# First splits of two feed-forward layers placed in the part in front, with a later store wait and earlier first loads

## What was changed

VectorE's order gets four steps `head` and ScalarE's order one, all in turn 12 only: they split the first tokens and the gate weights of the first group into tiles that outlive the recurrence. The loads that they need are issued before turn 10 instead of before turn 12. The wait for the last stores of `x1` moves from the end of the recurrence into the sync engine's program of the gated layer, behind the weight loads. The gated layer's first product waits for the gate weights alone, and the value weights are awaited before the value product. At the end of the gated layer, in its last block, the first tokens and the first weight tile of the next layer are split, into tiles and into columns of `g_hi` that are no longer read; the second layer's `h_hi` and `h_lo` lie in `g_lo`. ScalarE's loop over the gated layer's last two blocks is written out.

```diff
-    mask_a.0 mask_a.1 scan.0 mask_a.2 mask_a.3 mask_a.4 mask_a.5 scale_y.2 lab.0 first.0 first.1 mask_r.0 mask_r.1
-    scan.1 decay.0 mask_r.2 scale_y.0 mask_r.3 next.0 scale_a.0 scale_kb.0 mask_r.4 mask_r.5 scale_y.1 next.1
+    mask_a.0 mask_a.1 scan.0 mask_a.2 mask_a.3 mask_a.4 mask_a.5 scale_y.2 lab.0 first.0 first.1 mask_r.0 mask_r.1 head.0
+    scan.1 decay.0 mask_r.2 scale_y.0 head.2 mask_r.3 head.1 next.0 scale_a.0 scale_kb.0 head.3 mask_r.4 mask_r.5 scale_y.1 next.1
...
-    dm.0 b.0 am.2 b.1 vu.0 u1.0 lab.5 low.0 vu.1 u1.1 b.2 kb.0 vu.2 u2.0 low.1 u1.2 state.0 y.0 state.1 kb.1
+    dm.0 b.0 am.2 b.1 vu.0 u1.0 lab.5 low.0 vu.1 u1.1 b.2 kb.0 vu.2 u2.0 low.1 u1.2 state.0 y.0 head.0 state.1 kb.1
...
+        if name == "head":
+            if turn == PAIRS:
+                yield name, 0, int(x)
+            continue
...
-            for k in range(PAIRS):
+            for k in range(PAIRS - 2):
                 turn(k)
-            sp.wait_ge(kbt_done, 2 * PAIRS)
-            sp.wait_ge(st_y[0], 16 * 5 * (PAIRS // 2 - 1))
-            sp.wait_ge(st_y[1], 16 * 5 * (PAIRS // 2 - 1))
+            sp.wait_ge(prod_done, 2 * PAIRS)
+            sp.wait_ge(ga_done, 6 * PAIRS)
+            sp.wait_ge(tr_done, TR_USE["kb", PAIRS - 1, 2] + 1)
+            sp.wait_ge(st_y[0], 16 * 5)
+            sp.wait_ge(st_y[1], 16 * 5)
             gated.load_x(sp, 0)
             gated.load_weights(sp, 0)
-            turn(PAIRS)
-            turn(PAIRS + 1)
-            sp.wait_ge(st_y[0], 16 * 5 * (PAIRS // 2))
-            sp.wait_ge(st_y[1], 16 * 5 * (PAIRS // 2))
+            for k in range(PAIRS - 2, PAIRS + 2):
+                turn(k)
...
+            def first_halves(part):
+
+                raw, hi, lo = gated.x_raw[0], x_hi[:, 0], x_lo[:, 0]
+                if part == 0:
+                    dve.wait_ge(gated.ld_x[0], 48)
+                    dve.wait_ge(b_done, 3 * PAIRS)
+                    copy(hi, raw).then_inc(gated.split, 1)
+                elif part == 1:
+                    dve.wait_ge(gated.split, 1)
+                    nc.vector.tensor_tensor(lo, raw[:, 0:2, :], hi[:, 0:2, :].bitcast(F32),
+                                            op=ALU.subtract).then_inc(gated.split, 1)
+                elif part == 2:
+                    dve.wait_ge(gated.split, 1)
+                    nc.vector.tensor_tensor(hi[64:128, 2, :], raw[64:128, 2, :], hi[64:128, 2, :].bitcast(F32),
+                                            op=ALU.subtract).then_inc(gated.split, 1)
+                else:
+                    dve.wait_ge(gated.wt_hi, 1)
+                    cols = slice(0, gated.PER * 128)
+                    nc.vector.tensor_tensor(g_lo[:, :, cols], gated.raw_in(0, 0), g_hi[:, :, cols].bitcast(F32),
+                                            op=ALU.subtract).then_inc(gated.wt_lo, 1)
...
+            def first_gate_weights():
+                act.wait_ge(gated.ld_wt[0][0], 48)
+                act.wait_ge(low_done, 3 * PAIRS)
+                act.wait_ge(lab_kept_p, len(LAB_POOL) * PAIRS)
+                copy(g_hi[:, :, 0:gated.PER * 128], gated.raw_in(0, 0)).then_inc(gated.wt_hi, 1)
...
+        self.first_hi, self.first_lo = (left[:, :, 384 * n:384 * n + 384].rearrange("p k (n f) -> p n k f", n=3)
+                                        for n in range(2))
+        self.split, self.wt_hi, self.wt_lo = (ctx.enter_context(nc.semaphore(n)) for n in ("m_split", "m_wt_hi", "m_wt_lo"))
...
+            for n in range(2):
+                sp.wait_ge(inputs.st_y[n], 16 * 5 * (PAIRS // 2))
...
                 if isinstance(i, int) and i == 0:
-                    pe.wait_ge(wt_lo, 3 * (m // PER) + 2)
+                    pe.wait_ge(wt_lo, 3 * (m // PER) + 1)
                 pe.wait_ge(gate_done, since(i * M1 + (m - 1)))
                 cols = slice(128 * m, 128 * (m + 1))
                 products(nc, p_gate[m % 2][:, :], g_hi, g_lo, x_hi[:, b], x_lo[:, b], cols)
+                if isinstance(i, int) and i == 0:
+                    pe.wait_ge(wt_lo, 3 * (m // PER) + 2)
...
+                    if k == 0 and j == 0:
+                        continue
...
+            def next_first_hi():
+                act.wait_ge(next_weights.ld_in[0], 9 * 16)
+                act.wait_ge(gv_done, (BLOCKS - 1) * M1 + 6)
+                nc.scalar.activation(next_weights.first_hi, next_weights.raw_in[:, 0],
+                                     ACT.Copy).then_inc(next_weights.wt_hi, 1)
...
+                    if last and m == 6:
+                        next_first_hi()
...
-            with act.Fori(1, BLOCKS // 2) as two:
+            with act.Fori(1, BLOCKS // 2 - 1) as two:
                 i = two * 2
                 run_block(i, 0)
                 run_block(i + 1, 1)
+            run_block(BLOCKS - 2, 0)
+            run_block(BLOCKS - 1, 1, True)
...
-
-            split_x(0, 0)
+                    if m == 4 and not split_next:
+                        next_split()
+                    if m == 8 and not split_next:
+                        next_first_lo()
+
+            def next_split():
+                def ready():
+                    dve.wait_ge(gv_done, (BLOCKS - 1) * M1)
+                    dve.wait_ge(fold_done, 3)
+                    dve.wait_ge(x2_done, 1)
+                layer_inputs(nc, dve, ready, x2[:, 0], x_hi[:, 0], x_lo[:, 0], next_weights.split, 0)
+
+            def next_first_lo():
+                dve.wait_ge(next_weights.wt_hi, 1)
+                dve.wait_ge(gv_done, (BLOCKS - 1) * M1 + 6)
+                nc.vector.tensor_tensor(next_weights.first_lo, next_weights.raw_in[:, 0],
+                                        next_weights.first_hi.bitcast(F32), op=ALU.subtract).then_inc(next_weights.wt_lo, 1)
...
+        h_hi, h_lo = (left[:, n, 0:2 * TOK].rearrange("p (b t) -> p b t", b=2) for n in range(2))
...
-                    products(nc, bank_of(b, m, n)[:, :], w_hi[:, n], w_lo[:, n], x_hi[:, b], x_lo[:, b], cols).then_inc(p_done, 1)
+                    of_hi, of_lo = (w_hi, w_lo) if m else (weights.first_hi, weights.first_lo)
+                    products(nc, bank_of(b, m, n)[:, :], of_hi[:, n], of_lo[:, n], x_hi[:, b], x_lo[:, b], cols).then_inc(p_done, 1)
...
-                act.wait_ge(ld_in[at], 9 * loads)
-                nc.scalar.activation(w_hi[:, :, :, cols], raw_in[:, at], ACT.Copy).then_inc(wt_hi, 1)
+                if m:
+                    act.wait_ge(ld_in[at], 9 * loads)
+                    nc.scalar.activation(w_hi[:, :, :, cols], raw_in[:, at], ACT.Copy).then_inc(wt_hi, 1)
...
-            split_x(0, 0)
...
-        recurrence(nc, w_in, a_in, kb_in, r_in, rm_in, v_in, x1, gated)
+
+        with ExitStack() as early:
+            a_t = early.enter_context(nc.sbuf_tensor("a_t", [E3, 5, SLOTS, PT], F32))
+            a_m = early.enter_context(nc.sbuf_tensor("a_m", [E3, 2, 4, 3 * PT], F32))
+            ak = early.enter_context(nc.sbuf_tensor("ak", [128, 4, 2, 16, PT], F32))
+        x_hi = ctx.enter_context(nc.sbuf_tensor("x_hi", [128, 2, KT, TOK], F32R))
+        x_lo = ctx.enter_context(nc.sbuf_tensor("x_lo", [128, 2, 2, TOK], F32R))
+        g_hi, g_lo = (ctx.enter_context(nc.sbuf_tensor(n, [128, KT, F1], F32R)) for n in ("g_hi", "g_lo"))
+        y_t = ctx.enter_context(nc.sbuf_tensor("y_t", [E3, 2, SLOTS, PT], F32))
+        recurrence(nc, w_in, a_in, kb_in, r_in, rm_in, v_in, x1, gated, a_t, a_m, ak, x_hi, x_lo, g_hi, g_lo, y_t)
```

More of the change, by code:

```diff
@@ L157, in bc, with recurrence @@
     return ap.broadcast_to(shape)
-def recurrence(nc, w_in, a_in, kb_in, r_in, rm_in, v_in, x1_out, gated):
+def recurrence(nc, w_in, a_in, kb_in, r_in, rm_in, v_in, x1_out, gated, a_t, a_m, ak, x_hi, x_lo, g_hi, g_lo, y_t):
     ctx = ExitStack()
@@ L182, in recurrence @@
         kb_t = gated.lent_w[0:E3, :].rearrange("e (n s x) -> e n s x", n=2, s=SLOTS)
-        a_t = sb("a_t", [E3, 5, SLOTS, PT])
-        a_m = sb("a_m", [E3, 2, 4, 3 * PT])
         r_t = sb("r_t", [E3, 2, SLOTS, PT])
@@ L189, in recurrence @@
         vu_rows = sb("vu_rows", [128, 3, 2, ROWS])
-        ak = sb("ak", [128, 4, 2, 16, PT])
         gr_m = sb("gr_m", [128, 2, 6, PT])
@@ L200, in recurrence @@
         y_rows = sb("y_rows", [128, 2, 2 * E3])
-        y_t = sb("y_t", [E3, 2, SLOTS, PT])
         bank = [ctx.enter_context(nc.psum_tensor(f"bank{n}", [128, 512], F32)) for n in range(8)]
@@ L208, in recurrence @@
         ld_v = [sem(f"ld_v{x}") for x in range(3)]
-        ld_w, ld_kb, ld_r, ld_rm, st_y = ([sem(f"{n}{x}") for x in range(2)]
-                                          for n in ("ld_w", "ld_kb", "ld_r", "ld_rm", "st_y"))
+        ld_w, ld_kb, ld_r, ld_rm = ([sem(f"{n}{x}") for x in range(2)] for n in ("ld_w", "ld_kb", "ld_r", "ld_rm"))
+        st_y = gated.st_y
         consts = sem("consts")
@@ L811, in scale_y @@
                                         op=ALU.mult).then_inc(yt_kept, 1)
+            def first_halves(part):
[17 more added lines that the diff above has]
```

(59 more changed lines are left out.)

## The program it belongs to

```python
for t in range(S):
    y[:, :, t] = np.einsum('bhd,bhde->bhe', rt, state)
    Sa = np.einsum('bhde,bhe->bhd', state, at)
    state_decay = state * wt[:, :, None, :] - np.einsum('bhd,bhe->bhde', Sa, bt)
    state = state_decay + np.einsum('bhd,bhe->bhde', vt, kt)
...
x = y.transpose(0, 2, 1, 3).reshape(3072, 320)
gate = 1.0 / (1.0 + np.exp(-(x @ w_gate)))          # w_gate, w_val: 320 x 1536
x = (gate * (x @ w_val)) @ w_out                    # w_out: 1536 x 320
h = np.maximum(np.maximum(x @ w1, x @ w2), x @ w3)  # w1, w2, w3: 320 x 768
out = h @ m_out                                     # 768 x 320
```

## The kernel as it stood

| what | value |
|---|---|
| time, median of 3 | 1076.66 us (1075.97 to 1077.82) |
| profiled execution, its own time | 1073.69 us |
| its span | 1071.9 us |
| mean granted TensorE clock | 0.954 |
| TensorE busy | 1003.3 us (94%) |
| VectorE busy | 526.4 us (49%) |
| ScalarE busy | 417.8 us (39%) |
| GpSimd busy | 247.7 us (23%) |

### Its profile

How to read it: one execution, slowest core, us unless ns; L and a number is a source line. 1 busy time by engine, 2 the same in 40 slices (tenths; PEclk the granted TensorE clock), 3 DMA queues, 4 the chain that set the end, 5 groups by cost and what they waited for, 6 DMA issues and landing times. The chain is left out here.

```text
span 1071.9 us, 21630 instructions
## 1 busy us (share of the span) xinstructions
PE 1003.3 (94%) x8760; PEld 845.3 (79%) x8760; DVE 526.4 (49%) x844; ACT 417.8 (39%) x960; POOL 247.7 (23%) x397
## 2 busy tenths in 40 slices
PE   6668999999999959999999999999979999999998
PEld 4547888888888848888888888888858888888886
DVE  7797787878754335533233332323245342343332
ACT  3325777777776634322222222222233221121111
POOL 6638878787863000000000000000000000000000
PEclk8655999999999989999999999999999999999999
DMA  7722655555333255300003000000003000000000
GB/s 200 172 70 57 141 144 145 142 143 144 79 77 81 66 155 170 101 0 30 1 1 86 1 1 1 0 0 0 0 1 113 3 22 25 1 25 25 0 25 24
DMA packets 53248, 66.23 MB, mean 62 GB/s; under 512 B 19944, under 2 KB 40680, under 8 KB 53160
## 3 DMA queue, kind: packets, MB, share of 16 engines
q1 hardware_dynamic: 53160, 65.00, 23.0%
HBM read 57.12 MB, written 7.86 MB: 61 GB/s over the span
## 5 line engine op out<-in xcount | busy, mean ns | idle before, releaser
L1267 DVE TENSOR_TENSOR hid<-gate,gbank 128x512 f32<-128x512 f32 x72 | 49.5, 687 | 203.7 <-ACT gate L1213 203.7
L998 PE MATMUL mbank<-x_hi,w_hi 128*128 128x512 f32 x324 | 127.5, 393 | 6.7 <-DVE w_lo L1452 6.7
L1213 ACT ACTIVATE gate<-gbank 128x512 f32<-128x512 f32 x72 | 43.1, 598 | 226.1 <-PE gbank L998 226.1
L998 PE MATMUL mbank<-x_hi,w_lo 128*128 128x512 f32 x324 | 126.9, 392 | 0.0
L1469 DVE TENSOR_TENSOR hid<-hid,mbank 128x512 f32<-128x512 f32 x72 | 49.4, 687 | 97.0 <-PE mbank L998 93.9
L406 POOL TENSOR_TENSOR inv_step<-lab 128x150 f32<-128x150 f32 (+14 forms) x125 | 84.3, 675 | 36.6 <-DVE lab L414 27.2
L998 PE MATMUL gbank<-x_hi,g_hi 128*128 128x512 f32 x216 | 84.9, 393 | 8.0 <-DVE v_lo L1247 8.0
L414 POOL TENSOR_TENSOR lab<-lab,inv_step 128x150 f32<-128x150 f32 (+14 forms) x125 | 85.4, 683 | 9.8
L998 PE MATMUL mbank<-x_lo,w_hi 128*128 128x512 f32 x216 | 85.2, 394 | 0.0
L1168 PE MATMUL gbank<-h_hi,o_hi 128*128 128x512 f32 x216 | 84.1, 390 | 1.0 <-DVE h_lo L1273 1.0
L998 PE MATMUL gbank<-x_hi,g_lo 128*128 128x512 f32 x216 | 84.7, 392 | 0.0
(11 more groups left out here) (135 smaller groups left out, 2112.4 us busy)
## 6 DMA issues: line engine op xcount, KB each, us to landing
lent_w<-kb_in SPq DMA_DIRECT2D x12, 720.0 KB, 7.4
r_m<-rm_in SPq DMA_DIRECT2D x24, 360.0 KB, 3.7
lent_x<-w_in SPq DMA_DIRECT2D x10, 742.5 KB, 7.0
a_t<-a_in SPq DMA_DIRECT2D x12, 360.0 KB, 4.1
r_t<-r_in SPq DMA_DIRECT2D x11, 360.0 KB, 8.0
vu_rows<-v_in SPq DMA_DIRECT2D x24, 160.0 KB, 6.9
out<-o_sb SPq DMA_DIRECT2D x6, 640.0 KB, 3.2
x<-y_t SPq DMA_DIRECT2D x48, 60.0 KB, 3.8
```

What stands on the lines that cost most here:

```text
L998: last = mm(out, w, x, start=n == 0, stop=n == len(seq) - 1)
L1213: nc.scalar.activation(gate[:, m % 2, :], p_gate[m % 2][:, :], ACT.Sigmoid).then_inc(gate_done, 1)
L1267: nc.vector.tensor_tensor(hid[:, m % 2, :], gate[:, m % 2, :], p_val[m % 2][:, :], op=ALU.mult).then_inc(hid_done, 1)
```

## A guess before measuring

TensorE, busy 94% of the span, was taken to set the layers' pace, so shorter gaps reach the end in full. First boundary 5.4 us, second 6.1 us: 1076.66 - 5.4 - 6.1 = 1065.2 us, between 1061.5 and 1069.5.

## Timing with the edit

Change in run time: -1.2%.

The changed kernel takes 1064.88 us (median of 4 runs, 1063.57 to 1065.62) against 1077.24 us before (median of 4, 1075.97 to 1078.84). The ratio on record is 0.9877, with a 95% interval of 0.9853 to 0.9902, which is 10.6 to 15.8 us less; the two medians are 12.4 us apart.

What follows compares the result with a forecast made beforehand.

Steps and rivals of the forecast that it cites:

- The start of the gated layer: First boundary: TensorE's first matmul of the gated layer near 394.3 us instead of 402.41 us, 8.1 us sooner.
- In front of the last store's issue: Last turns: 2.47 us idle for r_m vanishes with earlier loads, added VectorE splits take back about 1 us; 1.4 us remain.
- Behind the store's issue: First boundary: without store wait and splits, the block ends right behind the store's issue, about 395.6 us; 6.8 us gained.
- What is given back at the first output product: Gated layer: ScalarE waits for second weight group, moved only 3.2 us; first output product holds TensorE about 2.7 us.
- The gap of the second layer: Second boundary: tokens and first weights ready, so TensorE starts at about 799.6 us instead of 803.99 us; 4.4 us.
- Its clock: Second layer's start: no half clock, at which 10 matmuls took 4.00 us; about 1.7 us more.
- The way to a slower end: Recurrence: early loads hold sync engine, row loads come late, splits delay masks; two 7 us stalls, near 1085 us; slower: 0.04.

Runs made afterwards that it cites:

- the first boundary alone: Changed kernel with the second boundary put back as before (second layer's first splits at its start, gated layer's last-block loop rolled up); 1073.06 us, ratio 0.9958.
- the second alone: Changed kernel with the first boundary put back as before (loads before turn 12, store awaited at recurrence's end, first splits in gated layer); 1070.73 us, ratio 0.9956.

## Looking back

### Why the prediction was right

The prediction gave 1065.2 us, with a range from 1061.5 to 1069.5 us; 1064.88 us was measured. Its reasons were that TensorE sets the pace of both feed-forward layers, so that a shorter gap at either boundary reaches the end in full, that part of the first gain is given back at the first output product, and that the second layer starts sooner and at full clock.

**The main cause.** At each boundary TensorE waited for splits that were made only after all engines had passed the boundary, and at the first one the boundary itself waited for the last store to land. With both sets of splits made ahead, its idle time in front of the gated layer went from 8.04 to 1.92 us and in front of the second layer from 6.72 to 2.44 us in the profiles. Neither side makes the gain alone: with the first boundary alone the kernel took 1073.06 us (ratio 0.9958, 0.9942 to 0.9975), with the second alone 1070.73 us (0.9956, 0.9930 to 0.9982), with both 1064.88 us (0.9877, 0.9853 to 0.9902). By the medians that is 4.3 and 6.7 us apart and 12.4 us together; the intervals are too wide to say whether the two add up exactly.

**The start of the gated layer.** It was forecast at about 394.3 us, 8.1 us sooner. It came at 394.21 us in the profile; counted from VectorE's first mask in the recurrence's last turn it came 8.63 us sooner. The forecast had two terms, and their errors went opposite ways. In front of the last store's issue it counted 1.4 us: 2.47 us of idle time, read as the wait for the r_m load that stood behind the early loads of the gated layer, less about 1 us for the added splits. With these loads moved up alone this stretch was 3.2 us shorter in the trace, since the idle time was gone and the clock did not fall there either, and the added splits took back 0.7 us (the last store's issue follows the mask by 10.92 us in the changed kernel and by 10.24 us with the loads alone); that leaves 2.5 us.

Behind the store's issue it counted 6.8 us, with the first product right behind it; 6.1 us came (7.55 us before, 1.43 us after), because 1.25 us passed between that issue and the next block's first load. With the wait for the last store put back into the changed kernel, the stretch was 1.3 us longer, so that of these 6.1 us some 1.3 us are the store's wait. The other 4.8 us are, by this subtraction and not by a run of their own, the moved splits and the earlier start of the first product, which no longer waits for the value weights. All these are differences of single traces.

**What is given back at the first output product.** The forecast was 2.7 us, because ScalarE makes the high parts of the second weight group before the first sigmoid, and their loads start only with the gated layer. In the profile it was 3.28 us. The prediction's two figures, 8.1 us of gain and 3.2 us by which these parts move, leave 4.9 us; it does not say how it came from there to 2.7 us. The trace of before has the missing 2.2 us: ScalarE idled 1.49 us before its first sigmoid, and the low part that the first output product needs (`h_lo`) was ready 0.72 us before TensorE came to it. The high parts did move by 3.2 us, and the rest of the difference is the larger gain in front. Up to the first output product the kernel was 5.35 us ahead, against 5.4 us forecast. With the first sigmoid put ahead of that group, the idle time was zero, and the kernel took 1061.99 us against 1064.88 us. So the reading of this dependence was right.

**A cost that was not forecast.** In the changed kernel's profile the clock fell to 0.50 behind that idle time, from 407.9 to 411.3 us, and cost 1.73 us more. Net the first boundary gave 8.63 - 3.28 - 1.73 = 3.6 us in that execution, not 5.4 us. It is not there each time: with 8 matmuls added at the other boundary, and nothing else changed, TensorE idled 3.05 us at the same place and the clock stayed at 1.00.

**The gap of the second layer.** The forecast was that the second layer starts 4.4 us sooner, where VectorE began its splits before; 4.28 us was measured, in all five traces that have the new splits to within 0.05 us.

**Its clock.** The forecast was 1.7 us from a start at full clock. In the changed kernel's profile the clock fell half a microsecond after the start, and only 0.60 us was won. In the other four traces with the new splits, one of them with the added matmuls, it stayed at 1.00 and 2.2 us was won (13.18 to about 10.97 us for 48 matmuls). The forecast is a little small for those executions, and for a reason that can be seen: it took the half clock from a window of 4.00 us, but in the trace of before the clock was at 0.50 from the layer's start at 803.99 to 808.6 us, 4.6 us. It is too large for the changed kernel's own profile. That the second layer starts at full clock held; that it stays there did not hold each time.

**The sum.** By the stages of the two profiles the change is worth 8.5 us; where the clock does not fall behind the wait nor at the second start it is 8.5 + 1.6 + 1.6 = 11.7 us (between the changed kernel's profile and the run with matmuls added the two stretches differ by 1.60 and 1.62 us). The medians differ by 12.4 us, with an interval of 10.6 to 15.8 us. The profiled execution of before was the quickest of its kernel that was timed beside it, 3.55 us under the median. The recurrence's part ahead of its last turn is no source of gain: the 70.4 us up to the first mask of the last pair are the same in all eight traces to within 0.05 us. What lies ahead of that ended anywhere from 311.1 to 317.2 us, with both ends in kernels that have the old places of the tiles and the same program there, and this spread is half as large as the gain looked for; whether the new places of the tiles change anything in that part stays open. So the closeness of 1065.2 to 1064.88 us is partly luck: a term of 1.4 us was 2.5 us, one of 6.8 us was 6.1 us, and the two that the clock decides, 1.73 us at the first boundary and 1.6 us at the second, come in some executions and not in others. The two ends of the range are the better claim.

**The way to a slower end.** It was that the early loads would hold up the recurrence. With these loads moved alone the kernel took 1074.27 us against 1076.90 us (0.9952 to 0.9995), and the recurrence's 70.4 us from an r_m load ahead of them to the last pair's first mask stayed as long as before, so they did not.

### What to carry to other kernels

Where all engines meet at a boundary and one of them bounds what follows, look for all work that it waits for behind the boundary although that work needs nothing from there: splits, casts and first loads belong into the idle time of the part in front, and a store's wait belongs where its data or its buffer is needed. Then follow the second thing that the bounding engine needs, for the gain is given back there if another engine works through its list in the old order; here one sigmoid behind one group of weights held back 2.6 us in the traces, 4.3 us where the clock fell behind the wait, of a gain of 8.6 us. Judge such a change by stretches between the same instructions in several traces, since the difference of two single profiles was 8.1 us where the medians said 12.4 us.

### What the runs showed of the hardware

Behind short idle times the granted clock fell late. It stayed at 1.00 through idle times of TensorE of 3.17 us and 2.44 us in the changed kernel and fell to 0.50 when the engine had been at work again for 1.4 us and 0.5 us. In the gap of 6.72 us of the kernel before it fell while the engine still idled, at 801.8 us, with TensorE idle since 797.3 us. Nor does the same idle time always bring a fall: after 3.17 and 2.05 us of it 1.7 us were lost to a fall in two executions, after 3.05 and 2.72 us only 0.1 us in two others; at the second boundary 2.44 us of idle time was followed by a fall in one execution of four, and in all three with 6.7 us the clock fell. At the first boundary it was at 0.50 within half a microsecond of the gated layer's first matmul in all eight traces, also in the changed kernel, where TensorE idled only 1.92 us there but had been busy for 1.36 of the 4.00 us from 390 to 394 us. The Trainium skill (TensorE: Matmul & The Clock Gate, Part 1) says that the gate is set "based on how busy the PE has been recently"; the traces agree, since each of these falls came in or shortly behind a stretch with idle time, but the length of one gap alone did not decide.

The recurrence, which has short matmuls and many waits, varies most. Up to the first mask of the last pair it took 381.43 us in the profile of before and 387.60 us in that with the loads moved, though both run the same program up to turn 10. The difference is all made ahead of the load issued at 311.07 and 317.19 us, as shown above. Part of it is the clock. The windows from 120 to 160 us, first of before, show full clock,

```profile
120.00:160.00 40.00, 38.44 (x665) 33.37 (x662) 35.62 (x61) 32.99 (x94) 31.59 (x52) 1.00 0.71 171
```

and then, in the kernel with the loads moved, 0.87 with fewer matmuls done:

```profile
120.00:160.00 40.00, 37.59 (x626) 32.35 (x611) 32.80 (x56) 27.50 (x78) 31.11 (x54) 0.87 0.59 139
```

Over whole runs of before the time follows the mean granted clock, though loosely: 1074.17 us at 0.952 and 1082.22 us at 0.946, but 1076.48 us both at 0.954 and at 0.949.
